# Attention stage: keys and values in tiles of 128 rows of one head, the state product with 128-row operands

## The chip, the cores and the metric

The kernel runs on one core of one Trainium2 chip. The metric is the device time of one execution in microseconds (us), as a median of several runs. Engines are named as the profile names them: PE is TensorE's matmuls, PEld its weight loads, DVE is VectorE, ACT ScalarE, POOL GpSimd, SP SyncE, which here only issues DMAs.

## What is computed

The program is a chain of three layers over 4 batches of 576 tokens: linear attention with 8 heads of 64, a dense feed-forward layer, and a layer in which each token goes to one of 8 experts. The change touches the attention alone:

```python
q, k, v = (4, 8, 576, 64)          # batch, heads, tokens, head width; w_phi is (64, 128)

def phi(x):
    proj = x @ w_phi
    proj = proj - max(abs(proj))   # over the 128 features of one token
    return concat([exp(proj), exp(-proj)])
q_p, k_p = phi(q), phi(k)
kv  = einsum('bhsf,bhsd->bhfd', k_p, v)     # the state: 256 features x 64
z   = sum(k_p, axis=tokens)
num = einsum('bhsf,bhfd->bhsd', q_p, kv)
den = einsum('bhsf,bhf->bhs', q_p, z) + 1e-6
attn = num / den
```

The sum over tokens in kv and z runs over all 576 tokens of a head, so the order of k's and v's rows does not matter, as long as both have the same. The order of q's rows sets the order of the output's.

## The kernel before

**Units.** The 32 heads (4 batches x 8) are worked on in 16 units of two heads each: a head of an even batch and the same head of the next batch. In each tile of 128 partitions one head of the unit has partitions 0 to 63, the other 64 to 127 (`HALVES`). A head's 576 rows are 9 rows on each of 64 partitions (T = 9): a partition reads 9 consecutive rows, 2304 bytes. `qk_raw` holds 9 slots of q and then 9 of k, `vv` 9 slots of v with a column of ones behind the 64 (VW = 65), which gives z along with kv. `qk_raw`, `proj`, `kp` and `vv` are double-buffered by the parity of the unit.

**The state product.** For each unit, sign (exp(proj) and exp(-proj)), tile t and half, one float32 matmul takes 64 rows of `kp` as weights (64 x 128) and 64 rows of `vv` as moving operand (64 x 65), and accumulates over t in the bank of that half (`KV_BANK + half`): 2 x 9 x 2 = 36 matmuls. A float32 matmul appears in the trace as two pairs of weight load and matmul.

**Steps.** A software pipeline has three stages in one step s: unit s is loaded and its first transposes are made, unit s-1 is projected, unit s-2 gets its state product and its output. TensorE's order within a step is written out by hand in `step` (printed below): `transposes` (L1316) turns q and k so that the 64 columns lie on partitions, `project` (L1328) multiplies by w_phi, `turn_q` (L1339) turns the projected q, `state(g)` (L1355) is a third of the state product, `output` (L1371) multiplies q by the state. Each third of `state` stands between a transpose and its evacuation: while ScalarE empties the two banks of a transpose, TensorE works on the state.

ScalarE evacuates transposes (L761), takes the exponentials (L766, L767 for q, L774, L775 for k) and copies the state (L782). VectorE finds the maximum (L915), subtracts it (L923), and divides (L932 to L938). SP's queue issues the loads in order: q and k of unit u when unit u-1's transposes are done (L504, L506), v of unit u-1 when the state product of unit u-3 is done (L511), and now and then a piece of the feed-forward weights. TensorE waits for v at the first third of the state product, and for q and k ahead of transposes(s, 0):

```python
pe.wait_ge(v_loaded[par], 32 * (u // 2) + 32)     # two DMAs of 16
pe.wait_ge(qk_loaded[par], 64 * (s // 2) + 64)    # four DMAs of 16
```

**Other lines that the prediction names.** L1475 is a product for the feed-forward's low-rank part (weights 128 x 128, 512 columns moving), which stands between the last two steps. L1483 and L1484 come next, behind the last `turn_q`. L1498 makes gate logits (weights 128 x 128, 9 columns moving), L1517 and L1518 a count of tokens by expert (128 x 128, 72 columns moving). L1428 to L1430 are the products of the two feed-forward layers.

Of the kernel before, what the change touches and what calls it, by code (L numbers as in the profile page):

```python
# [27 lines left out]
ds = bass.ds  # L28


def moe_kernel(nc, q, k, v, w_phi, U, V, w_ch1, w_ch2, w_gate, w_local, w1, w2, out, debug=None):
    B, H, S, D = q.shape
    NF = w_phi.shape[1]
    DM = H * D
    RANK = U.shape[1]
    FF = w_ch1.shape[1]
    E, _, FE = w1.shape
    P = 128
    HALF = P // 2
    T = S // HALF  # L40
# [5 lines left out]
    GT = T // NG  # L46
    OT = (5, T - 5)
    OUTS = len(OT)
    VW = D + 1
# [19 lines left out]
    EP = KC * FE // ECH  # L69

    q_rows = q.rearrange("b h (p t) d -> (b h) p t d", t=T)
    k_rows = k.rearrange("b h (p t) d -> (b h) p t d", t=T)
    v_rows = v.rearrange("b h (p t) d -> (b h) p t d", t=T)
    w_ch1_rows = w_ch1.rearrange("(c p) f -> p c f", p=P)
    w_ch2_rows = w_ch2.rearrange("(c p) f -> p c f", p=P)
    w1_rows = w1.rearrange("e (c p) f -> e p c f", p=P)
# [6 lines left out]
    with ctx:  # L83
        stack = [ctx]

        def sb(name, shape, dt=F32):
            return stack[-1].enter_context(nc.sbuf_tensor(name, shape, dt))

        def sem(name):
            return ctx.enter_context(nc.semaphore(name))  # L90
# [91 lines left out]
        qk_raw = [sb(f"qk_raw{i}", [P, 2 * T, D]) for i in range(2)]  # L182
        qkT = sb("qkT", [P, NG, GT, P])
        proj = [sb(f"proj{i}", [P, 2 * T, NF]) for i in range(2)]
        kp = [sb(f"kp{i}", [P, NG, GT, 2, NF]) for i in range(2)]
        qpT = sb("qpT", [P, NG, 2, GT, P])
        vv = [sb(f"vv{i}", [P, T, VW]) for i in range(2)]
# [41 lines left out]
        first = sb("first", [P, TILES])  # L229
# [55 lines left out]
        bank = ctx.enter_context(nc.psum_tensor("bank", [P, 8, 512], F32))  # L285
# [21 lines left out]
        qk_loaded = [sem(f"qk_loaded{i}") for i in range(2)]  # L307
        v_loaded = [sem(f"v_loaded{i}") for i in range(2)]
# [72 lines left out]
        def attention_steps(eng, step):  # L381
# [5 lines left out]
            for s in range(UNITS, UNITS + 2):  # L387
                step(s, s % 2, range(s - 2, UNITS))

        def active(units, s, lag):  # L390
            return units is None or (s - lag) in units

# [45 lines left out]
        TURN_BANK, P_BANK, KV_BANK = 0, 2, 6  # L438
        HALVES = (slice(0, HALF), slice(HALF, P))
# [55 lines left out]

        @block.sync
        def _(sp):
            def halves(u):
                for half in range(2):
                    yield slice(HALF * half, HALF * half + HALF), u + u // H * H + half * H  # L500

            def load_qk(u, par):
                for part, row in halves(u):
                    sp.dma_start(qk_raw[par][part, 0:T, :], q_rows[ds(row, 1)].rearrange("o p t d -> (o p) t d"))\  # L504
                      .then_inc(qk_loaded[par], 16)
                    sp.dma_start(qk_raw[par][part, T:2 * T, :],  # L506
                                 k_rows[ds(row, 1)].rearrange("o p t d -> (o p) t d")).then_inc(qk_loaded[par], 16)

            def load_v(u, par):
                for part, row in halves(u):  # L510
                    sp.dma_start(vv[par][part, :, 0:D],  # L511
                                 v_rows[ds(row, 1)].rearrange("o p t d -> (o p) t d")).then_inc(v_loaded[par], 16)

            load_qk(0, 0)
            load_qk(1, 1)
            sp.wait_ge(v_padded, 2)
            load_v(0, 0)
            load_v(1, 1)
            def next_unit(u, par, first=False):
                sp.wait_ge(t_done, NG * (u - 1))  # L520
                load_qk(u, par)
                if not first:
                    sp.wait_ge(kv_done, u - 2)
                    load_v(u - 1, 1 - par)
# [6 lines left out]
            for half in range(2):  # L531
                part, rank = slice(HALF * half, HALF * half + HALF), slice(RANK * half, RANK * half + RANK)
# [220 lines left out]
        def _(act):  # L753
# [3 lines left out]
            def step(s, par, units):  # L757
# [19 lines left out]
                def evac_kv():  # L777
                    u = s - 2
                    act.wait_ge(kv_done, u + 1)
                    if not (isinstance(u, int) and u == 0):  # L780
                        act.wait_ge(n_done, OUTS * u)
                    act.activation(kv[:, :, :], bank[:, KV_BANK:KV_BANK + 2, 0:2 * VW], ACT.Copy)\  # L782
                       .then_inc(kv_out, 1)

                older, newer, newest = active(units, s, 2), active(units, s, 1), active(units, s, 0)
                if older:
                    exp_k(s - 2, par, 1)
# [110 lines left out]
        def _(dve):  # L898
# [9 lines left out]
            def step(s, par, units):  # L908
# [33 lines left out]
                if active(units, s, 3):  # L942
                    divide(s - 3, 0)
                    divide(s - 3, 1)
                if active(units, s, 1):
                    center(0)
                    center(1)
                    center(2)
# [355 lines left out]
        def _(pe):  # L1304
# [3 lines left out]
            def step(s, par, units):  # L1308
                older, newer, newest = active(units, s, 2), active(units, s, 1), active(units, s, 0)

                def transposes(s, par, g):
                    settled(pe)
                    for t in range(GT):
                        n = 2 * (g * GT + t)
                        for half, rr in enumerate(HALVES):
                            mm = pe.transpose(bank[:, TURN_BANK + half, t * HALF:t * HALF + HALF],  # L1316
                                              qk_raw[par][rr, n:n + 2, :].rearrange("p a d -> p (a d)"), ident[rr, rr])
                    mm.then_inc(t_done, 1)
# [24 lines left out]
                def state(g):  # L1343

                    u = s - 2
                    if g < 2:
                        pe.wait_ge(kp_done, NG * u + NG - 1 + g)
                    if g == 0:
                        pe.wait_ge(v_loaded[par], 32 * (u // 2) + 32)
                        if not (isinstance(u, int) and u == 0):  # L1350
                            pe.wait_ge(n_out, OUTS * u)
                    for n in range(2 * T * g // NG, 2 * T * (g + 1) // NG):
                        sign, t = n // T, n % T
                        for half, rr in enumerate(HALVES):
                            mm = pe.matmul(bank[:, KV_BANK + half, sign * VW:(sign + 1) * VW],  # L1355
                                           kp[par][rr, t // GT, t % GT, sign, :], vv[par][rr, t, :],
                                           start=(t == 0), stop=(t == T - 1))
                    if g == NG - 1:
                        mm.then_inc(kv_done, 1)

# [26 lines left out]
                if older:  # L1387
                    state(0)
                if newest:
                    pe.wait_ge(qk_loaded[par], 64 * (s // 2) + 64)  # L1390
                    if older:
                        pe.wait_ge(qp_done, NG * (s - 2) + 1)
                    elif newer:
                        pe.wait_ge(t_out, NG * s)
                    transposes(s, par, 0)
                if older:
                    state(1)
                    if newest:
                        pe.wait_ge(t_out, NG * s + 1)
                    else:  # L1400
                        pe.wait_ge(qp_done, NG * (s - 2) + 1)
                    turn_q(1)
                    state(2)
# [116 lines left out]
            def early(stage_):  # L1520
# [10 lines left out]
                elif stage_ == "ids":  # L1531
# [5 lines left out]
                    mm.then_inc(r_pe, 1)  # L1537

            attention_steps(pe, step)
            pe.wait_ge(gates_loaded, 16 + 16 * KC)  # L1540
            pe.wait_ge(wst_split, W1P)
# [77 lines left out]
            for i in range(BLK):  # L1619
                pe.wait_ge(x2_ready, C - BLK + i + 1)  # L1620
                for c in range(KC):
                    mm = pe.transpose(bank[:, LAST_BANKS[i], c * P:c * P + P], rows[:, C - BLK + i, c * P:c * P + P],
                                      ident[:, :])
                mm.then_inc(lastT_done, 1)
            pe.wait_ge(early_known, 1)
            for i in (0, 2, 1):
# [4 lines left out]
                for c in range(KC):  # L1631
                    mm = pe.matmul(bank[:, 7, i * LG:i * LG + LG], x2T[:, c, i * P:i * P + P], gates[:, c, :],
                                   start=(c == 0), stop=(c == KC - 1))
# [15 lines left out]
            for c in range(C):  # L1649
                if c % BLK == 0:  # L1650
                    pe.wait_ge(oh_ready, c // BLK + 1)
                mm = pe.matmul(bank[:, 7, 0:2 * TP], oh_row[:, c, :], oh_ab[:, c].rearrange("p a b -> p (a b)"),
                               start=(c == 0), stop=(c == C - 1))
# [13 lines left out]
            for c in range(C):  # L1667
                mm = pe.matmul(bank[:, 6, 0:3 * TP], oh_row[:, c, :], oh_p[:, c].rearrange("p a b -> p (a b)"),
                               start=(c == 0), stop=(c == C - 1))
            mm.then_inc(r_pe, 1)  # L1670
            down_part(2, 0, range(2, NEC))
            pe.wait_ge(tables_ready, 1)
            expert_steps(pe, step)


# [21 lines left out]
```

## Time and profile before

| | us |
|---|---|
| three runs, median (lowest to highest) | 925.66 (923.27 to 926.76) |
| profiled execution, its own time | 920.65 |
| its span, first to last instruction | 918.8 |
| TensorE matmuls busy in the span | 890.6 (97%) |
| TensorE weight loads busy | 781.3 (85%) |
| VectorE, ScalarE, GpSimd busy | 324.1, 250.1, 147.4 |
| state product, L1355, matmuls busy (1152 records) | 76.0 |
| granted TensorE clock, mean over the span | 0.984 of full |

The span is that of one execution under the profiler. The attention takes about its first 192 us, the rest is the two feed-forward layers. Busy time of matmuls counts each record from its start to its modelled end, with overlaps counted once; the mean of one record (279 ns for L1355) is a latency, and much longer than the distance from one record to the next. In the timeline each row is a group of consecutive instructions of one line: its start, the time from there to the end of its last instruction, engine, line, operation, what it writes and reads, for TensorE the shape of the array that it uses (rows*columns) and of its operand, and the count. In square brackets stands idle time ahead of it, with what ended it. A row of a stretch gives its limits, its length, then for PE, PEld, DVE, ACT and POOL the busy time and the count of instructions, the granted clock, the busy share of the DMA engines and their GB/s.

### The profile page before, as it was taken

What the parts mean: (1) busy time and instruction counts of PE and PEld (TensorE: products, weight loads), DVE (VectorE), ACT (ScalarE), POOL (GpSimd) and SP (SyncE); (2) the same over time, 40 slices, a digit from 0 to 9 for tenths busy, and PEclk for the clock granted to TensorE, in tenths of its full rate; (3) what the DMA queues carried; (4) which work ended last, traced back from release to release, by engine and by line L of the source; (5) the groups of instructions that cost most, each with busy time, mean ns of one, the idle gap of its engine ahead of it and who ended that gap; (6) DMA issues with size and microseconds to landing.
All of it is one profiled execution on the core that took longest, in us unless ns stands there. A gap on an engine that the chain in (4) does not pass through costs nothing.

```text
span 918.8 us, 18915 instructions
## 1 busy us (share of the span) xinstructions
PE 890.6 (97%) x7112; PEld 781.3 (85%) x7113; DVE 324.1 (35%) x612; ACT 250.1 (27%) x497; POOL 147.4 (16%) x150
## 2 busy tenths in 40 slices
PE   5999999999999999999999999999999999999996
PEld 4999999788999999799998999998877877778774
DVE  4476667431122122113124233212665342342221
ACT  3566666521111111011111101101225332431221
POOL 0211112456000000000000000054132122122111
PEclk9799999999999999999999999999999999999998
DMA  5553443122000000000000001041126251311101
GB/s 132 119 136 100 124 118 94 60 70 70 1 35 1 1 35 1 1 1 35 1 0 35 1 1 47 1 143 41 47 101 254 76 192 38 128 46 40 34 35 41
DMA packets 41884, 55.84 MB, mean 61 GB/s; under 512 B 24944, under 2 KB 25072, under 8 KB 41840
## 3 DMA queue, kind: packets, MB, share of 16 engines
q1 hardware_dynamic: 38320, 44.66, 15.6%
q0 software_dynamic: 3360, 10.49, 3.4%
q8 instruction: 33, 0.54, 0.2%
q14 instruction: 11, 0.09, 0.0%
q10 hardware_dynamic: 160, 0.07, 0.0%
HBM read 45.76 MB, written 9.96 MB: 61 GB/s over the span
## 4 chain that ended last, share of the span: by engine, by line
PE 91%; DVE 3%; issue 3%; ACT 1%; DMA 1%; SPq 0%; ACTq 0%; DVEq 0%; POOL 0%; POOLq 0%
PE bank L1428 22%; PE bank L1430 21%; PE bank L1429 21%; PE bank L1355 7%; PE bank L1371 4%; PE bank L1328 4%; PE bank L1475 2%; PE bank L1603 2%; PE bank L1339 2%; PE bank L1493 1%; PE bank L1498 1%; PE bank L1316 1%; PE bank L1555 1%; DMA rows<-in_moe_w 1%; ACT W L838 1%
## 5 line engine op out<-in xcount | busy, mean ns | idle before, releaser
L965 DVE SCALAR_TENSOR_TENSOR hid_lo<-bank,hid_hi 128x384 fp32r<-128x384 f32 x96 | 53.6, 558 | 314.5 <-ACT hid_hi L813 314.5
L813 ACT ACTIVATE hid_hi<-bank 128x384 fp32r<-128x384 f32 x96 | 47.2, 492 | 371.9 <-PE bank L1430 371.9
L1428 PE MATMUL bank<-uT_hi,W 128*128 128x384 f32 x384 | 129.4, 337 | 0.3 <-DVE uT_lo L982 0.3
L1430 PE MATMUL bank<-uT_hi,W 128*128 128x384 f32 x384 | 129.6, 337 | 0.0
L1429 PE MATMUL bank<-uT_lo,W 128*128 128x384 f32 x384 | 128.9, 336 | 0.0
L1428 PE MATMUL bank<-W,hid_hi 128*128 128x512 f32 x288 | 118.0, 410 | 0.0
L1430 PE MATMUL bank<-W,hid_lo 128*128 128x512 f32 x288 | 114.3, 397 | 0.0
L1429 PE MATMUL bank<-W,hid_hi 128*128 128x512 f32 x288 | 114.0, 396 | 0.0
L1355 PE MATMUL bank<-vv,kp 64*128 64x65 f32 x1152 | 76.0, 279 | 0.0
L1428 PEld LDWEIGHTS bank<-uT_hi,W 128*128 128x128 f32 x384 | 72.1, 188 | 4.2 <-DVE uT_lo L982 0.5
L1429 PEld LDWEIGHTS bank<-uT_lo,W 128*128 128x128 f32 x384 | 72.1, 188 | 3.7
L1355 PEld LDWEIGHTS bank<-vv,kp 64*128 64x128 f32 x1152 | 73.4, 197 | 0.0
L1430 PEld LDWEIGHTS bank<-uT_hi,W 128*128 128x128 f32 x384 | 72.0, 188 | 0.0
L1428 PE MATMUL bank<-W,hT_hi 128*128 (+1 forms) x160 | 66.6, 416 | 5.4 <-DVE hT_lo L1176 5.2
L1176 DVE TENSOR_TENSOR hT_lo<-bank,hT_hi 128x512 fp32r<-128x512 f32 x40 | 27.6, 691 | 107.9 <-ACT hT_hi L865 107.9
L1428 PE MATMUL bank<-W,xT_hi 128*128 (+1 forms) x160 | 65.2, 408 | 0.5 <-issue 0.3
L1430 PEld LDWEIGHTS bank<-W,hid_lo 128*128 128x128 f32 x288 | 54.7, 190 | 12.5
L1429 PEld LDWEIGHTS bank<-W,hid_hi 128*128 128x128 f32 x288 | 55.0, 191 | 9.8 <-issue 0.2
L1430 PE MATMUL bank<-W,xT_lo 128*128 (+1 forms) x160 | 63.2, 395 | 0.0
L1428 PEld LDWEIGHTS bank<-W,hid_hi 128*128 128x128 f32 x288 | 55.0, 191 | 9.5 <-issue 0.5
L1429 PE MATMUL bank<-W,xT_hi 128*128 (+1 forms) x160 | 63.0, 394 | 0.0
L1429 PE MATMUL bank<-W,hT_hi 128*128 (+1 forms) x160 | 62.8, 392 | 0.0
(229 smaller groups left out, 1299.0 us busy)
## 6 DMA issues: line engine op xcount, KB each, us to landing
rows<-in_moe_w SPq DMA_DIRECT2D x16, 1024.0 KB, 6.6
stage<-in_moe_w_ch SPq DMA_DIRECT2D x16, 512.0 KB, 4.1
qk_raw<-in_q SPq DMA_DIRECT2D x32, 144.0 KB, 2.9
qk_raw<-in_k SPq DMA_DIRECT2D x32, 144.0 KB, 2.9
vv<-in_v SPq DMA_DIRECT2D x32, 144.0 KB, 3.2
x_rows<-rows SPq DMA_DIRECT2D x6, 768.0 KB
out<-stage,oid_now POOLq DMA_INDIRECT x20, 2.8
u_pair<-in_moe_U SPq DMA_DIRECT2D x4, 72.0 KB, 3.9
```

The source lines that it names most:

```text
L813: act.activation(hid_hi[:, n % 2], bank[:, HB[n % 2], 0:TOK], ACT.Relu).then_inc(hid_hi_out, 1)
L965: dve.scalar_tensor_tensor(out=hid_lo[:, n % 2], in0=bank[:, HB[n % 2], 0:TOK], scalar=0.0, in1=hid_hi[:, n % 2].bitcast(F32), op0=ALU.max ...
L1176: dve.tensor_tensor(hT_lo[:, 4 * g:4 * g + 4], bank[:, 2 + g, :].rearrange("p (c n) -> p c n", c=4), hT_hi[:, 4 * g:4 * g + 4].bitcast(F32 ...
L1328: mm = pe.matmul(bank[:, pair + a, t * NF:t * NF + NF], qkT[rr, g, t, :], wphi[rr, :], start=True, stop=True)
L1339: mm = pe.transpose(bank[:, TURN_BANK + half, t * HALF:t * HALF + HALF], proj[par][rr, g * GT + t, :], ident[rr, rr])
L1355: mm = pe.matmul(bank[:, KV_BANK + half, sign * VW:(sign + 1) * VW], kp[par][rr, t // GT, t % GT, sign, :], vv[par][rr, t, :], start=(t == ...
L1371: mm = pe.matmul(dst[rr, t, :], qpT[:, n // GT, sign, n % GT, rr], kv[:, half, VW * sign:VW * sign + VW], start=(sign == 0), stop=(sign == 1))
L1428: pe.matmul(dst, lhs_hi, rhs_hi, start=start, stop=False)
L1429: pe.matmul(dst, lhs_hi, rhs_lo, start=False, stop=False)
L1430: return pe.matmul(dst, lhs_lo, rhs_hi, start=False, stop=stop)
L1475: mm = pe.matmul(dst[:, 0:DM], u_pair[:, t].rearrange("p a r -> p (a r)"), rows[:, b * T + t, :], start=(t == 0), stop=(t == T - 1))
L1603: mm = pe.transpose(bank[:, 2 + g, c * P:c * P + P], hrow[:, (4 * g + c) * P:(4 * g + c + 1) * P], ident[:, :])
```

## The change

k and v of a unit are laid out so that as many tiles as possible hold 128 rows of one head: tiles 0 to 3 hold the first head on all partitions, tile 4 the first head on partitions 0 to 63 and the second on 64 to 127, tiles 5 to 8 the second head on all partitions. q stays as it was. Each partition then reads 5 consecutive rows (1280 bytes) and 4 (1024 bytes) in place of 9, in four DMAs for k and four for v in place of two each. The state product of a head takes four tiles with 128-row operands and one with 64 rows: 5 matmuls for each sign and head, 20 for a unit. The waits count the DMAs that there are now.

```diff
-    k_rows = k.rearrange("b h (p t) d -> (b h) p t d", t=T)
-    v_rows = v.rearrange("b h (p t) d -> (b h) p t d", t=T)
+    k_flat = k.rearrange("b h s d -> (b h) (s d)")
+    v_flat = v.rearrange("b h s d -> (b h) (s d)")
...
+        def heads(u):
+            return [u + u // H * H + half * H for half in range(2)]
+
+        def pieces(u):
+            MORE, LESS = T // 2 + 1, T // 2
+            first, second = heads(u)
+            low, high = HALVES
+            for part, tiles, row, start, n in ((low, slice(0, MORE), first, 0, MORE),
+                                               (high, slice(0, LESS), first, HALF * MORE, LESS),
+                                               (low, slice(MORE, T), second, 0, LESS),
+                                               (high, slice(LESS, T), second, HALF * LESS, MORE)):
+                yield part, tiles, lambda flat: flat[ds(row, 1), D * start:D * (start + HALF * n)]\
+                    .rearrange("o (p t d) -> (o p) t d", t=n, d=D)
...
             def load_qk(u, par):
-                for part, row in halves(u):
+                for part, row in zip(HALVES, heads(u)):
                     sp.dma_start(qk_raw[par][part, 0:T, :], q_rows[ds(row, 1)].rearrange("o p t d -> (o p) t d"))\
                       .then_inc(qk_loaded[par], 16)
-                    sp.dma_start(qk_raw[par][part, T:2 * T, :],
-                                 k_rows[ds(row, 1)].rearrange("o p t d -> (o p) t d")).then_inc(qk_loaded[par], 16)
+                for part, tiles, rows_of in pieces(u):
+                    sp.dma_start(qk_raw[par][part, T + tiles.start:T + tiles.stop, :], rows_of(k_flat))\
+                      .then_inc(qk_loaded[par], 16)
 
             def load_v(u, par):
-                for part, row in halves(u):
-                    sp.dma_start(vv[par][part, :, 0:D],
-                                 v_rows[ds(row, 1)].rearrange("o p t d -> (o p) t d")).then_inc(v_loaded[par], 16)
+                for part, tiles, rows_of in pieces(u):
+                    sp.dma_start(vv[par][part, tiles, 0:D], rows_of(v_flat)).then_inc(v_loaded[par], 16)
...
-                        pe.wait_ge(v_loaded[par], 32 * (u // 2) + 32)
+                        pe.wait_ge(v_loaded[par], 64 * (u // 2) + 64)
...
                     for n in range(2 * T * g // NG, 2 * T * (g + 1) // NG):
                         sign, t = n // T, n % T
-                        for half, rr in enumerate(HALVES):
-                            mm = pe.matmul(bank[:, KV_BANK + half, sign * VW:(sign + 1) * VW],
-                                           kp[par][rr, t // GT, t % GT, sign, :], vv[par][rr, t, :],
-                                           start=(t == 0), stop=(t == T - 1))
+                        for half, tiles in enumerate((range(0, T // 2 + 1), range(T // 2, T))):
+                            if t in tiles:
+                                rr = HALVES[half] if t == T // 2 else slice(0, P)
+                                mm = pe.matmul(bank[:, KV_BANK + half, sign * VW:(sign + 1) * VW],
+                                               kp[par][rr, t // GT, t % GT, sign, :], vv[par][rr, t, :],
+                                               start=(t == tiles[0]), stop=(t == tiles[-1]))
...
-                    pe.wait_ge(qk_loaded[par], 64 * (s // 2) + 64)
+                    pe.wait_ge(qk_loaded[par], 96 * (s // 2) + 96)
```

## Rows read from the trace of the kernel before

**Rows 1.** The page's 40 slices: TensorE's busy share and granted clock, in tenths.

```profile
PE   5999999999999999999999999999999999999996
PEclk9799999999999999999999999999999999999998
```

**Rows 2.** Stretch from 45 to 165 us: each engine's busy us, clock, DMA.

```profile
45.00:165.00 120.00, 118.54 (x2550) 113.81 (x2549) 82.65 (x140) 78.52 (x188) 23.82 (x15) 1.00 0.41 112
```

**Rows 3.** Waits, 45 to 165 us: who for whom, us in total, times, longest.

```profile
DVE top L915 <- PE bank L1328: 22.4, 12, 2.0
PEld bank L1339 <- issue: 3.4, 12, 0.3
```

**Rows 4.** Waits of SP's queue in the same stretch.

```profile
SPq L511 <- PE bank L1355: 43.0, 12, 8.1
```

**Rows 5.** Timeline, weight loads alone: start, length of the group, line, shape.

```profile
96.25 1.45 PEld L1355 LDWEIGHTS bank<-vv,kp 64*128 64x128 f32 x24
...
106.46 1.45 PEld L1355 LDWEIGHTS bank<-vv,kp 64*128 64x128 f32 x24
107.75 0.35 PEld L1316 LDWEIGHTS bank<-ident,qk_raw 64*128 64x128 f32 x6
107.98 1.46 PEld L1355 LDWEIGHTS bank<-vv,kp 64*128 64x128 f32 x24
```

**Rows 6.** Timeline, weight loads of short products of the full array.

```profile
294.10 2.82 PEld L1498 LDWEIGHTS bank<-gates,stage 128*128 128x128 f32 x24
...
532.64 0.30 PEld L1518 LDWEIGHTS bank<-onehot,ones 128*128 128x128 f32 x2
532.86 0.19 PEld L1428 LDWEIGHTS bank<-W,hid_hi 128*128 128x128 f32 x1
```

**Rows 7.** Groups of the same stretch by line: busy us, mean ns of one.

```profile
L1355 PE MATMUL bank<-vv,kp 64*128 64x65 f32 x864 | 54.4, 271 | 0.0
L1328 PE MATMUL bank<-wphi,qkT 64*128 64x128 f32 x420 | 32.0, 282 | 0.0
L1371 PE MATMUL bank<-kv,qpT 128*64 128x65 f32 x846 | 27.3, 223 | 0.0
```

**Rows 8.** Timeline around changes of shape, matmuls and weight loads, short windows.

```profile
104.11 0.46 PE L1371 MATMUL bank<-kv,qpT 128*64 128x65 f32 x10
...
104.50 0.27 PEld L1316 LDWEIGHTS bank<-ident,qk_raw 64*128 64x128 f32 x6
104.68 0.76 PEld L1328 LDWEIGHTS bank<-wphi,qkT 64*128 64x128 f32 x12
...
106.16 0.61 PE L1328 MATMUL bank<-wphi,qkT 64*128 64x128 f32 x7
...
106.57 1.48 PE L1355 MATMUL bank<-vv,kp 64*128 64x65 f32 x24
...
181.63 0.19 PEld L1475 LDWEIGHTS bank<-rows,u_pair 128*128 128x128 f32 x1 [0.24 <-issue]
182.06 0.19 PEld L1475 LDWEIGHTS bank<-rows,u_pair 128*128 128x128 f32 x1 [0.24 <-issue]
183.01 0.26 PEld L1339 LDWEIGHTS bank<-ident,proj 64*128 64x128 f32 x6 [0.76 <-issue]
...
187.35 0.32 PEld L1339 LDWEIGHTS bank<-ident,proj 64*128 64x128 f32 x6
187.74 0.19 PEld L1483 LDWEIGHTS bank<-z_hi,v_hl 128*128 128x128 f32 x1
```

**Rows 9.** Timeline, matmuls of unit 0's state(0).

```profile
19.45 2.73 PE L1355 MATMUL bank<-vv,kp 64*128 64x65 f32 x24
```

**Rows 10.** Timeline of SP's queue in one step.

```profile
111.14 1.24 SPq L511 DMA_DIRECT2D vv<-in_v  x2
```

**Rows 11.** Timeline of the start: the fourth load's issue, the first matmuls.

```profile
2.90 0.60 SPq L506 DMA_DIRECT2D qk_raw<-in_k  x1
...
6.56 0.59 PE L1316 MATMUL bank<-ident,qk_raw 64*128 64x64 f32 x6 [6.56 <-DMA qk_raw<-in_k]
```

More of the change, by code:

```diff
@@ L497, in _ @@
         def _(sp):
-            def halves(u):
-                for half in range(2):
-                    yield slice(HALF * half, HALF * half + HALF), u + u // H * H + half * H
             def load_qk(u, par):
-                for part, row in halves(u):
+                for part, row in zip(HALVES, heads(u)):
                     sp.dma_start(qk_raw[par][part, 0:T, :], q_rows[ds(row, 1)].rearrange("o p t d -> (o p) t d"))\
                       .then_inc(qk_loaded[par], 16)
-                    sp.dma_start(qk_raw[par][part, T:2 * T, :],
-                                 k_rows[ds(row, 1)].rearrange("o p t d -> (o p) t d")).then_inc(qk_loaded[par], 16)
+                for part, tiles, rows_of in pieces(u):
+                    sp.dma_start(qk_raw[par][part, T + tiles.start:T + tiles.stop, :], rows_of(k_flat))\
+                      .then_inc(qk_loaded[par], 16)
             def load_v(u, par):
-                for part, row in halves(u):
-                    sp.dma_start(vv[par][part, :, 0:D],
-                                 v_rows[ds(row, 1)].rearrange("o p t d -> (o p) t d")).then_inc(v_loaded[par], 16)
+                for part, tiles, rows_of in pieces(u):
+                    sp.dma_start(vv[par][part, tiles, 0:D], rows_of(v_flat)).then_inc(v_loaded[par], 16)
             load_qk(0, 0)
```

## Prediction

> **What bounds the kernel now.** I read the page's slices first [rows 1]: TensorE is busy in nine tenths or more of all slices but the first, at full clock but for the second, which has 0.7. The row of one stretch [rows 2] says the same of the part that the change touches: from 45 to 165 us TensorE is busy 118.5 of 120.0 us, VectorE 82.7, ScalarE 78.5. Of the waits of that stretch [rows 3], VectorE's for TensorE is the longest in total; TensorE's own come to 3.4 us in 12 steps, all ahead of L1339, which follows transposes(s, 1) and project(2), not the state product. So whatever the state product takes on TensorE goes to the end in full, more or less of it alike. SP's queue waits 3.6 us a step for the end of the state product alone [rows 4]: loads have room.
>
> One step is 10.2 us: state(0) loads its first weights at 96.25 and at 106.46 [rows 5]. In a step TensorE runs transposes(s-1, 2), project(0), turn_q(0), project(1), state(0), transposes(s, 0), state(1), turn_q(1), state(2), transposes(s, 1), project(2), turn_q(2), output. A float32 matmul is two records: 36 products are 72.
>
> **What the 20 products cost in themselves: no less.** Before, the two 64-row halves work side by side. state(0) starts its 24 loads between 106.46 and 107.75, where the next line's begin [rows 5]: 12 pairs in 1.29 us, 0.11 us a pair. 72 records are 36 pairs, 3.9 to 4.0 us.
> After, 16 of the 20 products use all 128 rows and have no partner. What does one such record take? The logits' 24 loads (128x128, 9 columns moving) form a group of 2.82 us; less the last load's own 0.19, over 23, it is 0.114 us each. With 72 columns moving, two loads start at 532.64 and the next at 532.86, 0.11 each [rows 6]. The state product's 65 columns lie between 9 and 72, so I take 0.112. That makes 16 x 2 = 32 slots. The four half products of tile 4 are two pairs, 4 slots. Sum 36 slots of 0.11, as before: the difference is 0, bounds -0.1 to +0.1 us a unit.
> The Trainium skill (TensorE: Matmul & The Clock Gate, LDWEIGHTS) says that a weight load's time goes with its columns, not its rows; by a count of loads alone the state product would shrink to 40/72, some 1.7 us less a unit. The rows show why that count misleads: the 72 loads of before ran two at a time. That reading is rival C.
>
> **What it adds: changes of the array's shape.** Before, every record of a step is of shape 64*128 except output, 128*64. After, the state product is 128*128, with tile 4 at 64*128 in its middle, among transposes and projections that stay 64*128. What does a change of shape cost?
> - Same shape: the last matmul of state(0) starts at 106.57 + 1.48 - 0.27 = 107.78 [rows 7, 8] (the mean of one is 271 ns), and L1316's first load at 107.75, no later. From that to the next L1355's first load, behind six transposes, are 0.23 us [rows 5].
> - 128*64 to 64*128: the last L1371 matmul starts at 104.11 + 0.46 - 0.22 = 104.35, the next load at 104.50: 0.15 later, though the row shows no wait [rows 7, 8]. Against 107.78 and 107.75 this is +0.18. This change and the one from L1339 to L1371 stand in every step already.
> - 64*128 to 128*128: L1339's six loads at 187.35, L1483's first at 187.74 [rows 8]: 0.39 in place of 0.23, +0.16.
> - 128*128 to 64*128: L1475 starts a load each 0.43 us (181.63, 182.06; two passes of 512 columns at 2.4 GHz are 0.427), one matmul ahead. L1339's load behind it comes 0.95 us after the last: two streams of 0.43, and 0.09 more [rows 8]. Likewise 0.15 behind 65 columns is 0.054 of stream and 0.095 more.
> So one price in all directions: the next weights are not loaded under the running matmul, but some 0.095 us after its stream ends. That the array empties when its tiling mode changes, but not when only the tile does, is what the Trainium skill says (TensorEngine Tiling (Array Packing), Key Properties); it speaks against this change and names no price. By that rule the trace agrees.
>
> **Counting them.** The groups of state take tiles 0 to 5 of the first sign; 6 to 8 and 0 to 2; 3 to 8. Per unit:
> 1. project(1) to state(0). Now the first load starts with the last projection matmuls (106.16 + 0.61 - 0.28 = 106.49 [rows 7, 8], against 106.46). After, it waits for their 128 columns, 0.107, and 0.095: +0.20.
> 2. Into and out of tile 4, twice, 4 changes. A load is 0.06 ahead of its matmul, and the next shape's load 0.15 behind that, 0.21 against a slot of 0.11: +0.10 each, +0.40. The 0.06 is an estimate from 0.11 less the stream of 0.054.
> 3. Around transposes(s, 0) and around turn_q(1): in +0.18, out +0.16; less 0.05, since six transposes behind a change take 0.18 (104.50 to 104.68) and not 0.23; less some 0.04, the stagger of the two halves, which the full shape has not. Twice +0.25 = +0.50.
> 4. state(2) to transposes(s, 1), which goes on to project(2) in its own shape: +0.10.
> Ten changes, +1.20 us a unit. Bounds: +0.8, with tile 4 free (its half products use a part of the same array, and no row shows that case), and +1.8, ten at 0.18.
> Is any of it hidden? TensorE's waits lie ahead of L1339 and come from the transposes just before; they stay. VectorE and ScalarE have 37 and 41 us of room in 120 [rows 2], and only wait longer. Hidden: 0.
>
> **Units that differ.** Unit 0's state product runs before the clock rises: 24 matmuls take 2.73 us at 19.45 [rows 9] against 1.48; the granted clock there is the lower level, 1.2 GHz, for part of the second slice [rows 1]. Price 1.8 times: 2.2 us. In the last two steps state(0) and state(1) follow each other without transposes between: 1.20 - 0.25 = 0.95 each, 1.9. Thirteen others: 15.6. Sum 19.7 us.
>
> **The loads.** k and v come in four transfers a unit each in place of two: 10 issues for 6, at 0.60 to 0.64 us on SP. In steady state that adds 2.5 us a step to a queue that waits 3.6 and more [rows 4]. v of unit s is issued at 111.14 [rows 10] and read two steps after 106.46, so 1.3 us later is still early; k is issued a step before its transposes. Packets of k shrink from 2304 bytes to 1280 and 1024; v's stay at 256. At the start there is no cover: TensorE begins at 6.56, when the fourth transfer, issued at 2.90, has landed [rows 11]. The sixth is issued 2 x 0.62 later: +1.25 us, bounds 0.8 (smaller pieces land sooner) and 2 (unit 1's six wait behind unit 0's six). The stages after attention take the same time, later.
>
> **Sum.** 0 + 19.7 + 1.25 = +21 us on the profiled execution of 920.65 us (span 918.8): 941.6. The three runs shown have a median of 925.66; so 946.5 us, +2.3%. A measurement of this kernel can tell about 0.5%, 4.6 us, from no change.
>
> **Rivals.**
> A, the forecast: ten changes a unit. By the bounds of 0.8 and 1.8 us a unit and 0.8 and 2 us at the start, some 13 to 31 us: 939 to 957. Chance 0.76.
> B, changes between row halves and the full array cost nothing in this stream. Against it are the two such changes in [rows 8]; for it, that each stands once, where a semaphore could have played a part. Then only the start is left: 927. Chance 0.08.
> C, faster: a full-array record takes no longer than a 64-row record's share, 0.054, since loads run ahead of short matmuls. 32 x 0.058 = 1.86 us a unit less, 29.7 us; with the changes of shape at their price 917, without them 897. It decides when a full record takes less than 0.112 - 1.28/32 = 0.072 us (1.20 a unit, and 0.08 for the start). Against it: 24 records at 0.114 and those at 0.11 [rows 6], with nothing else on the engine. Chance 0.06.
> D, slower still: a change waits for a matmul's whole latency, 0.27 us (L1355's [rows 7]), not for its stream. Then the next load comes 0.27 behind the last matmul's start in place of 0.05, 2.2 us a unit, some 35, and the start: 962. For it: the full-array changes seen stand behind transposes or long streams, none behind a short accumulating product. Chance 0.10.
>
> **Range and chances.** A's own range is 939 to 957. From 934 to 959 holds A, and the near ends of B and D: 8 in 10. Faster by over 0.5%: C, 0.06. Within 0.5%: B, 0.08. Slower: A and D, 0.86.
>
> **What would show it.** Right: L1355 with 640 records, its full-array loads 0.11 us apart; the load behind a change of shape 0.15 us after the last matmul's start; a step of 11.3 to 11.4 us in place of 10.2; VectorE's wait of L915 for L1328 (22.4 us in 12 [rows 3]) up by 1.2 us a step; TensorE's start at about 7.8 us; the stages after attention as long as before. Wrong: full loads 0.06 us apart (C), no gap at changes (B), gaps of 0.27 (D), or TensorE waiting for k or v.

## The result, and the profile after

The changed kernel took 942.25 us (median of 4 runs, 939.92 to 947.29) against 924.46 us for the kernel before (4 runs, 922.84 to 926.76). The ratio is 1.0228, with a 95% interval from 1.0192 to 1.0264: slower, by 2.3%. Measured again later it was 1.0256 (1.0225 to 1.0287). The forecast was 946.5 us, +2.3%, within 934 to 959.

The profiled execution took 940.84 us, its span 939.0 against 918.8. These are lines of its page: the slices, and the two groups of the state product, now L1367.

```profile
PE   5999999999999999999999999999998999999996
PEclk9799999999999999999999999999999999999999
...
L1367 PE MATMUL bank<-vv,kp 128*128 128x65 f32 (+1 forms) x640 | 87.0, 294 | 0.0
L1367 PEld LDWEIGHTS bank<-vv,kp 128*128 128x128 f32 (+1 forms) x640 | 75.9, 197 | 8.6
```

The state product has 640 records in place of 1152, and its matmuls are busy for 87.0 us in place of 76.0: fewer instructions took longer. Its loads, busy all through before, now have 8.6 us of idle time ahead of them.

One step, as the timeline of TensorE's weight loads shows it (L1326 transposes, L1338 projects, L1349 turns q, L1383 is output):

```profile
116.57 0.29 PEld L1349 LDWEIGHTS bank<-ident,proj 64*128 64x128 f32 x6
116.82 0.78 PEld L1338 LDWEIGHTS bank<-wphi,qkT 64*128 64x128 f32 x12
117.71 1.70 PEld L1367 LDWEIGHTS bank<-vv,kp 128*128 128x128 f32 x14
119.48 0.26 PEld L1326 LDWEIGHTS bank<-ident,qk_raw 64*128 64x128 f32 x6
119.81 1.42 PEld L1367 LDWEIGHTS bank<-vv,kp 128*128 128x128 f32 x12
121.30 0.27 PEld L1349 LDWEIGHTS bank<-ident,proj 64*128 64x128 f32 x6
121.63 1.70 PEld L1367 LDWEIGHTS bank<-vv,kp 128*128 128x128 f32 x14
123.40 0.26 PEld L1326 LDWEIGHTS bank<-ident,qk_raw 64*128 64x128 f32 x6
123.58 0.76 PEld L1338 LDWEIGHTS bank<-wphi,qkT 64*128 64x128 f32 x12
124.47 0.29 PEld L1349 LDWEIGHTS bank<-ident,proj 64*128 64x128 f32 x6
124.83 2.18 PEld L1383 LDWEIGHTS bank<-kv,qpT 128*64 128x64 f32 x72
...
129.21 0.97 PEld L1367 LDWEIGHTS bank<-vv,kp 128*128 128x128 f32 x8
```

Subtracting starts gives the time of each group. It is set against [rows 5] and the lines of the same step of before that follow it:

```profile
105.80 0.78 PEld L1328 LDWEIGHTS bank<-wphi,qkT 64*128 64x128 f32 x12
...
109.28 0.35 PEld L1339 LDWEIGHTS bank<-ident,proj 64*128 64x128 f32 x6
109.51 1.46 PEld L1355 LDWEIGHTS bank<-vv,kp 64*128 64x128 f32 x24
110.80 0.35 PEld L1316 LDWEIGHTS bank<-ident,qk_raw 64*128 64x128 f32 x6
111.04 0.79 PEld L1328 LDWEIGHTS bank<-wphi,qkT 64*128 64x128 f32 x12
112.11 0.29 PEld L1339 LDWEIGHTS bank<-ident,proj 64*128 64x128 f32 x6 [0.28 <-issue]
```

| start to the next group's start, us | before | after | |
|---|---|---|---|
| project(1) | 0.66 | 0.89 | +0.23 |
| state(0) | 1.29 | 1.77 | +0.48 |
| transposes(s, 0) | 0.23 | 0.33 | +0.10 |
| state(1) | 1.30 | 1.49 | +0.19 |
| turn_q(1) | 0.23 | 0.33 | +0.10 |
| state(2) | 1.29 | 1.77 | +0.48 |
| transposes(s, 1) | 0.24 | 0.18 | -0.06 |
| project(2) | 1.07 | 0.89 | -0.18 |

The sum is +1.34 us a step; a step is 11.50 us (117.71 to 129.21) where it was 10.2. state(1) has no tile 4: twelve slots without a change inside take 1.49 with the one behind them. state(0) and state(2) take 0.28 more for the two changes inside. Fourteen steps at 1.35, the last two at 1.2 each, make the last output end 21.4 us later. Neighbouring steps differ by some 0.05 us in turn; the mean from the third output's start to the thirteenth's is 11.55 us, and 10.19 before. The stages behind attention were 1.3 us shorter (723.6 us against 724.9 for the same 3620 matmul records). There the granted clock fell below full in fewer stretches than in the profile before; nothing shows that the change had a part in this.

### The profile page after: what moved, and what is told of

Same layout as the page of the kernel before. It is cut to its first block, busy times and chain, and to the rows that moved or that the text cites. A ratio compares the mean times of both kernels' runs of the same rounds, so it can differ in the third digit from the quotient of the medians.

```text
span 939.0 us, 18033 instructions
## 1 busy us (share of the span) xinstructions
PE 910.8 (97%) x6600; PEld 790.5 (84%) x6601; DVE 323.9 (34%) x612; ACT 250.5 (27%) x497; POOL 147.6 (16%) x150
## 4 chain that ended last, share of the span: by engine, by line
PE 91%; DVE 3%; issue 2%; DMA 1%; ACT 1%; SPq 1%; ACTq 0%; DVEq 0%; POOL 0%; POOLq 0%
PE bank L1440 21%; PE bank L1442 21%; PE bank L1441 20%; PE bank L1367 9%; PE bank L1383 4%; PE bank L1338 4%; PE bank L1349 2%; PE bank L1326 2%; PE bank L1487 2%; PE bank L1615 2%; PE bank L1505 1%; PE bank L1510 1%; DMA rows<-in_moe_w 1%; PE bank L1567 1%; ACT W L848 1%
## 5 line engine op out<-in xcount | busy, mean ns | idle before, releaser
L1367 PE MATMUL bank<-vv,kp 128*128 128x65 f32 (+1 forms) x640 | 87.0, 294 | 0.0
L1367 PEld LDWEIGHTS bank<-vv,kp 128*128 128x128 f32 (+1 forms) x640 | 75.9, 197 | 8.6
L925 DVE TENSOR_REDUCE top<-bank 128x6 f32<-128x768 f32 x48 | 45.7, 953 | 65.6 <-PE bank L1338 65.5
L1440 PE MATMUL bank<-W,xT_hi 128*128 (+1 forms) x160 | 64.7, 404 | 0.5 <-issue 0.3
L1441 PEld LDWEIGHTS bank<-W,hid_hi 128*128 128x128 f32 x288 | 54.7, 190 | 9.7 <-issue 0.2
L1442 PE MATMUL bank<-W,hT_lo 128*128 (+1 forms) x160 | 62.7, 392 | 0.0
```

Source lines behind the costliest of these rows:

```text
L925: dve.tensor_reduce(most, src, AX.X, ALU.max, apply_absolute_value=True).then_inc(top_done, 1)
L1440: pe.matmul(dst, lhs_hi, rhs_hi, start=start, stop=False)
L1441: pe.matmul(dst, lhs_hi, rhs_lo, start=False, stop=False)
L1442: return pe.matmul(dst, lhs_lo, rhs_hi, start=False, stop=stop)
```

## Experiments

**Is it the change of shape?** Three products were added to each unit of the kernel before, at the start of the first sign, between the signs and behind the last: once as pairs of 64 rows, once as single 128-row products. Nothing else differs. The function that adds one, first as a pair, then as a full product (the calls are left out):

```diff
+                    def extra():
+                        for half, rr in enumerate(HALVES):
+                            m = pe.matmul(bank[:, KV_BANK + half, 455:512], kp[par][rr, 0, 0, 0, :],
+                                          vv[par][rr, 0, 0:57], start=True, stop=True)
+                        return m
...
+                    def extra():
+                        return pe.matmul(bank[:, KV_BANK + 1, 455:512], kp[par][:, 0, 0, 0, :], vv[par][:, 0, 0:57],
+                                         start=True, stop=True)
...
```

> The kernel before with three extra products a unit, each as a pair of two 64-row halves side by side, written to unused columns: at the start of the first sign, between the signs and behind the last product. Both theories: three pairs are 6 slots of 0.11 us, +0.67 us a unit, +10.7 us: 935 us (+1.2%). It is the control of the next run.

> The same three extra products a unit in the same places, each as one 128-row product of the full array in place of a pair; all products of the reference stay 64-row pairs. The slots are the same 6. Theory of shape changes: six changes a unit at 0.10 to 0.20, in all about +0.8 us a unit over the run with pairs, +13 us: 948 us (+2.6% over before). Rival, that a change of shape costs nothing by itself and the 20-product form is slow for another reason: the same time as with pairs, 935 us.

Measured: pairs 932.95 us, 1.0134 of before (1.0107 to 1.016); full products 946.2 us, 1.0276 (1.0251 to 1.0302). The full form costs 13.2 us more for the same six slots: 0.14 us for each of its 6 x 16 changes. The timelines of the middle third of the state product, first with the pair (L1354), then with the full product (L1353):

```profile
113.23 0.79 PEld L1362 LDWEIGHTS bank<-vv,kp 64*128 64x128 f32 x12
113.90 0.34 PEld L1354 LDWEIGHTS bank<-vv,kp 64*128 64x128 f32 x4
114.12 0.78 PEld L1362 LDWEIGHTS bank<-vv,kp 64*128 64x128 f32 x12
```

```profile
109.55 0.76 PEld L1360 LDWEIGHTS bank<-vv,kp 64*128 64x128 f32 x12
110.38 0.30 PEld L1353 LDWEIGHTS bank<-vv,kp 128*128 128x128 f32 x2
110.74 0.75 PEld L1360 LDWEIGHTS bank<-vv,kp 64*128 64x128 f32 x12
```

From the first group to the third 0.89 us with the pair, 1.19 with the full product, whose own two loads (0.30 us) take about as long as the pair's four (0.34). Two changes cost 0.30, that is 0.15 each. The 0.14 from the times is a net price: the kernel with pairs still waits 0.28 us a step ahead of turn_q(2), as the kernel before does, and the one with full products does not. Where that wait went is told below. Rival B, changes for nothing, falls.

**Fewer changes, same work.** Tile 4's half products moved to the edges of the state product, where their neighbours have the same shape: six changes a unit in place of ten.

```diff
-                    for n in range(2 * T * g // NG, 2 * T * (g + 1) // NG):
-                        sign, t = n // T, n % T
+                    order_ = ([(0, MID)] + [(0, t) for t in range(T) if t != MID]
+                              + [(1, t) for t in range(T) if t != MID] + [(1, MID)])
+                    for sign, t in order_[2 * T * g // NG:2 * T * (g + 1) // NG]:
...
```

> The changed kernel with tile 4's half products moved to the edges of the state product: first of the first sign, right behind project(1), and last of the second sign, right ahead of transposes(s, 1), both neighbours of the same 64-row shape. The same 20 products and 36 slots, six changes of shape a unit in place of ten. Theory of shape changes: four fewer at 0.15 (a load now follows 0.203 us behind the matmul in place of 0.055), -0.59 us a unit, -9.5 us: 933 us, +0.9% over before; a step of 10.9 us in place of 11.5. Rival, that the full-array records themselves are what is slow: 942 us as the changed kernel.

Measured 936.42 us, 1.0178 of before (1.0155 to 1.0201); a step takes 11.02 us (output at 142.81 and at 153.83), 0.48 less than the changed kernel's and not 0.59 less. The reason is a wait. The end of a step in this form, TensorE's loads and then ScalarE (L792 copies the state, L771 evacuates transposes(s, 1)):

```profile
152.42 0.76 PEld L1338 LDWEIGHTS bank<-wphi,qkT 64*128 64x128 f32 x12
153.48 0.29 PEld L1349 LDWEIGHTS bank<-ident,proj 64*128 64x128 f32 x6 [0.29 <-issue]
...
152.59 0.39 ACT L792 ACTIVATE kv<-bank 128x260 f32<-128x260 f32 x1 [0.84 <-PE bank L1371]
152.88 0.48 ACT L771 ACTIVATE qkT<-bank 128x384 f32<-128x384 f32 x1
```

ScalarE copies the state before it evacuates the transposes, so turn_q(2) waits 0.29 us. The kernel before has the same wait (3.4 us in 12 steps [rows 3]), and the changed kernel has none. These are ScalarE's lines before and then after:

```profile
111.23 0.39 ACT L782 ACTIVATE kv<-bank 128x260 f32<-128x260 f32 x1 [0.55 <-PE bank L1355]
111.51 0.48 ACT L761 ACTIVATE qkT<-bank 128x384 f32<-128x384 f32 x1
```

```profile
123.59 0.39 ACT L792 ACTIVATE kv<-bank 128x260 f32<-128x260 f32 x1 [0.98 <-PE bank L1367]
123.87 0.49 ACT L771 ACTIVATE qkT<-bank 128x384 f32<-128x384 f32 x1
```

Before, the copy starts 0.43 us behind the first load of transposes(s, 1) (110.80), after the change only 0.19 us behind it (123.40): the shape change held the transposes back, and not the copy. So TensorE reaches turn_q(2) about when the evacuation ends. That is the -0.18 at project(2) in the table. The form with tile 4 at the edges has no shape change there, and has the wait again.

**Is that wait ScalarE's order?** On the kernel before, and on the form with tile 4 at the edges:

```diff
-                    evac_kv()
                 if newest:
                     evac_T(s, 1)
+                if older:
+                    evac_kv()
```

> The kernel before, with ScalarE's evacuation of transposes(s, 1) put ahead of its copy of the state. Theory: TensorE's wait of 0.28 us a step ahead of turn_q(2) comes from that copy, which stands first in ScalarE's order (0.39 us from 111.23); so the wait goes, 14 steps x 0.15 to 0.28 = 2 to 4 us less, -0.2 to -0.4%, unless output then waits for the state's copy. It tests why part of the shape changes was absorbed in the changed kernel. Rival, that the wait is the latency of the evacuation alone: no change.

> The form with tile 4's half products at the edges, and ScalarE's evacuation of transposes(s, 1) ahead of its copy of the state. In the changed kernel the shape change behind the state product hid the wait for that copy; at the edges it is back (0.29 us a step). Theory: the swap takes it away, a step of 10.9 us in place of 11.06, 937 less 2.5 us, and 0.8% under the changed kernel; still slower than before by 1.4%, by the six changes that are left. Rival, that the wait is not the copy's: as that form without the swap, +1.8%.

> The changed kernel once more, on one chip with the next two. Theory: +2.0 to +2.4% over before, no wait of TensorE ahead of turn_q(2), and nothing late among the loads.

> The kernel before with the swapped evacuations once more, to narrow its interval: 0.998 of before, a step of 10.0 us in place of 10.2.

The run of the changed kernel gave 943.36 us, 1.0256, a little above the 2.4% expected; it has no wait ahead of turn_q(2) and no late load. The swap on the kernel before: 918.66 us, 0.998 (0.9959 to 1.0001), and in the second run 917.98 us, 0.9983 (0.9961 to 1.0005). The end of its step:

```profile
118.22 0.78 PEld L1329 LDWEIGHTS bank<-wphi,qkT 64*128 64x128 f32 x12
119.12 0.29 PEld L1340 LDWEIGHTS bank<-ident,proj 64*128 64x128 f32 x6
119.48 1.66 PEld L1372 LDWEIGHTS bank<-kv,qpT 128*64 128x64 f32 x54
```

The wait is gone, project(2) to turn_q(2) is 0.90 us in place of 1.07, and a step 10.0 in place of 10.2 (output at 109.50 and 119.48). Fourteen times 0.17 is 2.4 us, 0.26%; each interval alone still touches 1, so the step is shown by the trace, the gain in time only likely. With tile 4 at the edges the swap gives 934.0 us, 1.0141 (1.0111 to 1.0172), 1.0% under the changed kernel's 943.36, measured beside it. The swap helps the kernel before too, so the price of its six changes is the distance to 917.98, that kernel with the swap: 16.0 us, 1.7%.

Three kernels with 36 slots now have no wait ahead of turn_q(2): the kernel before with the swap, the one with tile 4 at the edges and the swap, and the changed kernel. Their mean steps, from the third output's start to the thirteenth's, are 10.01, 10.91 and 11.55 us, with 0, 6 and 10 changes of shape in the state product: 0.15 us a change both times.

**Do full-array records take 0.112?** Tile 4's half products made with all 128 rows: four more slots, four changes fewer. Each head's state then takes in the other head's rows of tile 4.

```diff
-                                rr = HALVES[half] if t == T // 2 else slice(0, P)
+                                rr = slice(0, P)
```

> The changed kernel with tile 4's half products made with all 128 rows, so that each head's state takes in the other head's rows of tile 4 too (the sum is not the reference's there). 20 products, 40 slots in place of 36, six changes of shape in place of ten, all around transposes and projections. Theory: -4 x 0.148 + 4 x 0.112 = -0.14 us a unit, -2 us against the changed kernel, some +2% over before. Rival, that a full-array record costs what a half of a pair does, 0.054: 4 more of them cost 0.2 and 4 changes fewer save 0.59, -6 us. Rival, that tile 4's switching is free: +7 us.

```profile
112.36 2.18 PEld L1383 LDWEIGHTS bank<-kv,qpT 128*64 128x64 f32 x72
...
116.85 1.64 PEld L1367 LDWEIGHTS bank<-vv,kp 128*128 128x128 f32 x14
118.56 0.26 PEld L1326 LDWEIGHTS bank<-ident,qk_raw 64*128 64x128 f32 x6
...
123.84 1.25 PEld L1383 LDWEIGHTS bank<-kv,qpT 128*64 128x64 f32 x40
```

The time, 929.7 us, 1.011 (1.0076 to 1.0145), can't be read against the others: other attention values send the tokens to other experts, and this run's last layers were 11.6 us shorter (712.0 us behind attention in place of 723.6, with 3560 matmul records for 3620). The attention can be read. state(0) takes 1.71 us for 14 full records: 14 x 0.112 and 0.14 for the change behind them. It is 0.06 less than in the changed kernel, where two slots fewer and two changes more take 1.77. A step is 11.48 us, and the mean from the third output's start to the thirteenth's is 11.46, 0.09 less than the changed kernel's 11.55 where 0.14 less was expected; with free switches at tile 4 it would have been 0.45 more. So records of 0.054 (rival C) and free tile-4 switches are both excluded.

**All three thirds in one block**, with tile 4 at the edges: two changes, and no cover for ScalarE's evacuations.

```diff
                 if older:
                     state(0)
+                    state(1)
+                    state(2)
...
                 if older:
-                    state(1)
...
-                    state(2)
```

> The form with tile 4's half products at the edges, and the three thirds of the state product run as one block behind project(1): two changes of shape a unit in place of six, but nothing of TensorE's between transposes(s, 0), turn_q(1) and transposes(s, 1), whose banks ScalarE must empty. Theory: 4 changes fewer save 0.5 us a unit; waits of about 0.75 us (one evacuation) and 1.1 us (two) come, +1.3 us a unit net, +21 us over the form with tile 4 at the edges: 957 us, about +4% over before. Rival, that the changes are the larger part: faster than that form.

Measured 972.59 us, 1.0572 (1.0536 to 1.0607). That is 36 us over the form with tile 4 at the edges, where 21 were expected. One step's loads and the row of the stretch from 45 to 165 us:

```profile
137.24 0.32 PEld L1326 LDWEIGHTS bank<-ident,qk_raw 64*128 64x128 f32 x6
138.35 0.29 PEld L1349 LDWEIGHTS bank<-ident,proj 64*128 64x128 f32 x6 [0.78 <-issue]
139.80 0.42 PEld L1326 LDWEIGHTS bank<-ident,qk_raw 64*128 64x128 f32 x6 [1.16 <-issue]
140.08 1.43 PEld L1338 LDWEIGHTS bank<-wphi,qkT 64*128 64x128 f32 x12
...
45.00:165.00 120.00, 106.18 (x1634) 100.40 (x1630) 63.69 (x108) 59.29 (x139) 13.58 (x8) 0.88 0.31 85
```

The two waits, 0.78 and 1.16 us, are as forecast. What was missed is TensorE's clock: behind the idle time of each step it is granted the lower level, 1.2 GHz, for a while (mean 0.88 over the stretch, against 1.00 in the changed kernel and in the form with tile 4 at the edges), and twelve projection loads take 1.43 us in place of 0.78.

**The loads alone**, on the kernel before, k and v in pieces of 5 and 4 rows (v's part is shown):

```diff
...
+                    for tt in (slice(0, T // 2 + 1), slice(T // 2 + 1, T)):
+                        sp.dma_start(vv[par][part, tt, 0:D],
+                                     v_rows[ds(row, 1), :, tt, :].rearrange("o p t d -> (o p) t d"))\
+                          .then_inc(v_loaded[par], 16)
...
```

> The kernel before, with k and v each loaded in four transfers a unit (5 rows and 4 rows of each partition) in place of two; layout, products and order unchanged. Theory of shape changes: the transfers are hidden and cost nothing, 924.5 us, within 0.3% of before; TensorE starts at 6.6 us as in both traces. The prediction's term for the start would add 1.25 us. Rival, that the loads (16 more issues of SP, shorter packets, shared DMA engines) make a good part of the 18 us: 930 us or more.

Measured 928.62 us, 1.0075 (1.0048 to 1.0101), 7.6 us more than the 921.01 of before: neither theory. One place holds it, as SP's queue, TensorE's timeline and a stretch show:

```profile
44.54 2.49 SPq L508 DMA_DIRECT2D qk_raw<-in_k  x4
...
49.00 0.59 PE L1321 MATMUL bank<-ident,qk_raw 64*128 64x64 f32 x6 [1.95 <-DMA qk_raw<-in_k]
...
50.00:60.00 10.00, 10.00 (x147) 9.84 (x146) 2.27 (x4) 4.35 (x11) 0.00 (x0) 0.56 0.49 116
```

Once, from 31.7 to 42.2 us, SP issues small loads for the later layers in one burst. Unit 4's k stands behind it and, with more issues ahead, comes 1.95 us late; TensorE idles, and then has a clock of 0.56 from 50 to 60 us. The two steps that this falls into are 6.3 us longer together than two of the others, so the low clock costs some 4.3 us, more than the wait. If this is so, the burst only has to be issued where SP is idle, between these two pieces:

```diff
-            next_unit(3, 1)
+            sp.wait_ge(t_done, NG * 2)
+            load_qk(3, 1)
...
+            sp.wait_ge(kv_done, 1)
+            load_v(2, 0)
```

> The kernel before with k and v in four transfers each, as in the run with the loads alone, and the burst of small loads (two weight pieces, U, V and the gates) issued ahead of SP's wait for unit 1's state product, where the queue stood idle for 7 us, in place of behind it. Theory from that run's trace: its 7 us came from one place, unit 4's k issued behind the burst and 1.95 us late, after which the granted clock fell to half for 10 us. With the burst out of the way the wait at L1321 near 49 us and the low clock there are gone, and the time is that of before within 0.3%. Rival, a cost of the 16 extra issues or shorter packets spread over the units: +0.5% or more as before, with no single stall in the trace.

Measured 921.81 us, 1.0009 (0.9982 to 1.0035), the same as before with all 16 x 4 extra transfers. Unit 4's k is now issued from 36.05 and nothing waits:

```profile
36.05 3.20 SPq L508 DMA_DIRECT2D qk_raw<-in_k  x4
...
45.23 0.38 PE L1324 MATMUL bank<-ident,qk_raw 64*128 64x64 f32 x6
```

In the changed kernel, in both profiles taken, no such wait stands: its steps are longer, and unit 4's k is in time. So no part of its 2.3% is seen to come from the loads. At the shorter step of before they cost 0.75% until the burst was moved.

## Why the prediction was right

- **TensorE bounds the stage, all of it goes to the end**: right. In the stretch from 45 to 165 us it is busy 120.00 us of 120.00. VectorE's wait for the projection (L925 for L1338) is 32.6 us in 10 steps, +1.4 a step where +1.2 was forecast.
- **36 slots either way, 0**: right. Full-array loads come 0.112 us apart (12 in 1.42 us, less the last one's 0.19, over 11), and state(1) is 0.19 longer by its changes alone.
- **Ten changes, +1.20 us**: right in kind and number, but too small: the table gives 1.52, and the forecast had 0.12 a change for the 0.15 measured. Entering from project(1) +0.23 (forecast 0.20). Tile 4, 0.28 for each of the two passages (0.20). Around transposes(s, 0) and turn_q(1) 0.59 (0.50). State(2) to transposes(s, 1) 0.14 (0.10). The reason is a forecast some 0.05 too low for each change that leaves the full array: the last load of state(1) starts at 119.81 + 1.42 - 0.19 = 121.04 and L1349's first at 121.30, 0.26 later, where I had put 0.21 from rows with other shapes ahead of the change. Counted from the last matmul's start, the next load came 0.15 us later behind transposes and behind L1371, and 0.20 later behind a 65-column product of the full array. No run shows why these differ. Rival D, a wait for the whole latency of 0.27, is excluded in all three places.
- **Hidden: 0**: wrong by 0.18 us a step. I read TensorE's wait ahead of L1339 as one that stays. It depends on ScalarE's copy of the state, and the later start of transposes(s, 1) took it in. So 1.34 was measured for 1.20 because two errors of opposite sign nearly cancel, which is luck.
- **Unit 0 and the last two**: 1.4 where 2.2 was forecast, 1.2 where 0.95.
- **The start, +1.25 us**: wrong. TensorE starts at 6.55 us in place of 6.56. The page's issue groups of the first 7 us, before and then after, last column the time from issue to landing:

```profile
qk_raw<-in_k SPq DMA_DIRECT2D x4, 144.0 KB, 3.4
```

```profile
qk_raw<-in_k SPq DMA_DIRECT2D x3, 80.0 KB, 2.4
qk_raw<-in_k SPq DMA_DIRECT2D x3, 64.0 KB, 2.2
```

The sixth transfer was issued 1 us later and landed 1 us sooner after its issue. The bound named for it, 0.8, was still too high. The start's 1.25 us, which did not come, made up for most of what the units cost beyond the forecast: 21.4 us for 19.7.
- **Range**: the sum of the parts, +21 us, against +20.2 between the profiles and +17.8 between the medians; the interval of the ratio is 1.9% to 2.6%. The Trainium skill (TensorEngine Tiling (Array Packing), Key Properties) says that changing the tiling mode drains TensorE; the two kernels with extra products agree in so far as each change costs time, 0.14 us net. Whether the array empties, no run shows.

## What to carry to other kernels

Before merging half-height matmuls into full ones, ask whether the halves already ran side by side: then count slots, not instructions, and look at what shape the neighbours have. A change of TensorE's shape cost 0.15 us here, more than a whole slot of 0.11, so products of one shape belong together, and odd ones next to neighbours of their own shape. A wait that TensorE shows may belong to another engine's order, and a delay elsewhere may pay for it.

## What the hardware showed unasked

- A load behind a change of shape started 0.21 us after the last load of a transposing or a 128*64 group, and 0.26 us after the last load of the full-array group L1367, which has the same 65 columns moving as L1383's.
- With waits of 0.8 and 1.2 us in each step of 13.7, TensorE's clock was granted at half again and again (mean 0.88), and one wait of 1.95 us was followed by a clock of 0.56 from 50 to 60 us. The steps of before, whose longest wait is 0.3 us, keep 1.00.
- Smaller transfers landed sooner: k's took 2.9 us from issue in 144 KB, 2.4 in 80 KB and 2.2 in 64 KB, as medians of the whole execution, while q's of 144 KB stayed at 2.9 and 2.8. At the start this just made up for the later issue; there q's landed sooner too (2.9 for 3.4), so size is not all of it.
